# Products of the third chunk later on VectorE, and a longer run of filler products on TensorE, in a chunked linear-attention and two-MoE kernel

## The chip, the cores and the metric

The kernel runs on one core of one Trainium2 chip. The metric is the device time of one execution in microseconds. The kernel before was timed three times: 769.47 us is the median, 769.4 and 771.88 us are the lowest and the highest. The profile comes from an execution of its own that took 767.29 us.

## The reference

Three layers run one after the other. The first is a linear attention with a decaying state; batch 4, 8 heads, 768 positions, head size 48:

```python
for t in range(S):
    cur = np.einsum('bhd,bhe->bhde', u[None] * kt, vt)
    y[:, :, t] = np.einsum('bhd,bhde->bhe', rt, state + cur)
    state = wt[:, :, :, None] * state + np.einsum('bhd,bhe->bhde', kt, vt)
```

The second takes each of the 3072 rows x of 384 numbers:

```python
h = x @ w_in                                   # 384 -> 1024
sm = e / (np.sum(e, axis=-1, keepdims=True) + 1e-09)   # e = exp(h - max h)
solu = h * sm
ln = (solu - mu) / np.sqrt(var + 1e-06) * g_ln
out = ln @ w_out                               # 1024 -> 384
```

The third sends each row to the one of 8 experts with the largest logit: `gate * (max(x @ w1[e], 0) @ w2[e])`.

## The kernel before

The 768 positions are 12 chunks of 64. Loop step g (0 to 13) does three things at once: the six levels of chunk g, in which TensorE makes the 32x32-block score products of a level (L1124), VectorE multiplies the decay into r and k (`decay`, L548), copies the scores out under a mask (`scores`, L569) and halves the table of decays (`pyramid`, L555); the outputs and the state of chunk g-1, and the second layer's first rows of it; and the rest of the second layer and the routing for chunk g-2. Each engine has its own program, written out by hand in this order, and waits on semaphores. An instruction that waits holds up all that stands behind it on its engine. After the loop come 31 tiles of the expert layer.

The bonus of a position is the sum over a head of r times k times u. It is made on VectorE for a whole chunk in three instructions on one buffer, RKR: `product_k` (L518) multiplies r by k, `product_u` (L526) by u, and `bonus` (L533) sums. The buffer is single: SyncE loads the rows of the next chunk into it (`load_rows`, L201) once `bonus` has raised `c0_ready`. GpSimd then spreads the sums over the diagonals of the score tile A (`diagonal`, L336). In step g the products are those of chunk g+1; `product_k` stands at the head of the step, ahead of `decay(g, 0)`. Chunks 0 and 1 have theirs in step 0, chunk 2 in step 1, the first step with all parts of the attention ("first full step").

Steps 0 and 1 also prepare weights. In step 0 TensorE sums the columns of w_out (`column_means`, L1269, first after level 4, then after level 5), and VectorE subtracts them (`centre`, L501), the last of its step 0. In step 1 TensorE turns the result (`wc_transposed`, L1279) and multiplies it with the gate's weights (`logit_weights`, L1289, 8 columns wide), ScalarE rounds it (`wout_high`, L915), and VectorE makes the rest (`wout_low`, L507). Between the levels of chunk 0, where nothing else is ready, TensorE multiplies tiles of ones into a part of PSUM that nobody reads (`warm`, L1106): runs of 8, 8, 8, 9 and 9 products.

On TensorE, level l of a chunk waits for `decay` and `scores` of level l-1. On VectorE `hmax` (L604) waits for the products of `up` (L1212).

Of the kernel before, what the change touches and what calls it, by code (L numbers as in the profile page):

```python
# [10 lines left out]
NG = S // C  # L11
# [27 lines left out]
def build(nc, rkw, rk_rows, v, u_rows, w_in, g_ln, w_out, w_gate, w1, w2, out):  # L39
# [8 lines left out]
    with ctx:  # L48
# [78 lines left out]
        PH = ctx.enter_context(nc.psum_tensor("PH", [P, F], f32))  # L127
# [349 lines left out]
        def _(dve):  # L477
# [36 lines left out]
            def product_k(g):  # L514

                r, k = RKR[:, :, 0:DM], RKR[:, :, DM:2 * DM]
                dve.wait_ge(s["rkr_in"], 16 * (g + 1))
                nc.vector.tensor_tensor(r, r, k, ALU.mult).then_inc(s["z_step"], 1)  # L518
# [9 lines left out]
            def bonus(g):  # L528

                dve.wait_ge(s["z_ready"], g + 1)  # L530
                if g >= 1:
                    dve.wait_ge(s["diag_filled"], g)
                nc.vector.tensor_reduce(C0[:, :].rearrange("p (r h) -> p r h", r=2), RKR[:, :, 0:DM].rearrange("p r (h d) -> p r h d", h=H), AX,  # L533
                                        ALU.add).then_inc(s["c0_ready"], 1)

            def decay(g, l):

                b = 1 << l
                n = g * LV + l
                dve.wait_ge(s["lev_done"], n + 1)  # L540
                if l:
                    dve.wait_ge(s["t_done"], n)
                    dve.wait_ge(s["decayed"], n)
                else:
                    dve.wait_ge(w_chunk_in[g % 2], 16 * (g // 2 + 1))
                rk = view(RKW[g % 2][0:G, 0, 0:1], b, [[W - b, 2], [2 * b, W // 2 // b], [1, b]])
                by = RKW[g % 2][0:G, 2, 0:1] if l == 0 else T[l][:, 0:1]
                nc.vector.tensor_tensor(rk, rk, view(by, 0, [[1, 2], [2, W // 2 // b], [0, b]]), ALU.mult).then_inc(s["decayed"], 1)  # L548
# [8 lines left out]
            def scores(g, l):  # L557

                b = 1 << l
                if g == 0:  # L560
                    dve.wait_ge(s["mask_ready"], 2 * l + 2)
                if l == 0 and g == 0:
                    dve.wait_ge(s["a0_zeroed"], 1)
                elif l == LV - 1 and g == 0:
                    dve.wait_ge(s["diag_merged"], 1)
                elif l == 0:
                    dve.wait_ge(s["diag_filled"], g + 1)
                fence(dve)
                nc.vector.copy_predicated(  # L569
                    view(A[g % 2][:, 0, 0:1], b, [[H * C, 2], [2 * b, W // 4 // b], [1, b]]),  # L570
                    view(MASK[:, l, 0:1].bitcast(u32), 0, [[0, 2], [b, W // 4 // b], [1, b]]),
                    view(PL[:, 0:1], 0, [[512, 2], [b, W // 4 // b], [1, b]])).then_inc(s["lev_copied"], 1)
# [142 lines left out]
            for g in range(NG + 2):  # L715
                t0, t1, p1, c = 2 * g - 2, 2 * g - 1, 2 * g - 3, g - 2
                now, here, last_one = g < NG, 1 <= g <= NG, 2 <= g
                if 1 <= g < NG - 1:
                    product_k(g + 1)
                if now:  # L720
                    decay(g, 0)
                    scores(g, 0)
                    pyramid(g, 0)
                if here:
                    state_scale(g - 1)
                if 1 <= g < NG - 1:
                    product_u(g + 1)
                if now:
                    decay(g, 1)
                if here:  # L730
                    x_low(t0)
                if now:
                    scores(g, 1)
                    pyramid(g, 1)
                if g == 0:
                    product_k(0)
                    product_u(0)
                if here:
                    state_add(g - 1)
                if g == NG + 1:  # L740
                    dve.wait_ge(s["raw_in"], 96)
                    dve.wait_ge(s["h_done"], NT)
                    split(8, 1, 0)(0, 2)
                if last_one:
                    ln_low(p1, 0)
                    ln_low(p1, 1)
                if g == NG + 1:
                    dve.wait_ge(s["sc_ready"], NT)
                    split(8, 1, 0)(2, NP - 1)
                if g == 1:  # L750
                    bonus(2)
                    wout_low(0)
                if now:
                    decay(g, 2)
                    scores(g, 2)
                    pyramid(g, 2)
                if g == 0:
                    bonus(0)
                    win_low(0)
                    win_low(1)  # L760
                if here:
                    if g == 1:
                        wout_low(1)
                    hmax(t0)
                    if g == 1:
                        x_low(t1)
                        solu(t0)
                        logits_low()
                    else:
                        x_low(t1)  # L770
                        if g < NG - 1:
                            bonus(g + 1)
                        solu(t0)
                if now:
                    decay(g, 3)
                    scores(g, 3)
                    pyramid(g, 3)
                if g == 0:
                    win_low(2)
                    win_low(3)  # L780
                if last_one:
                    route1(c)
                if now:
                    decay(g, 4)
                    scores(g, 4)
                    pyramid(g, 4)
                if g == 0:
                    product_k(1)
                    diagonal_merged()
                if here:  # L790
                    ln_low(t0, 0)
                    hmax(t1)
                    ln_low(t0, 1)
                if now:
                    decay(g, 5)
                    scores(g, 5)
                    pyramid(g, 5)
                if here:
                    solu(t1)
                if last_one:  # L800
                    route2(c)
                if g == 0:
                    product_u(1)
                    bonus(1)
                    centre()
# [296 lines left out]
        def _(pe):  # L1102
            def warm(bank, n):

                for _ in range(n):
                    nc.tensor.matmul(bank, ONES[:, :], ONES[:, :].unsqueeze(1).to_broadcast([P, 4, P]), start=True, stop=True)  # L1106
# [247 lines left out]
            for g in range(NG + 2):  # L1354
# [47 lines left out]
                if now:  # L1402
                    levels(g, 3)
                if g == 0:
                    warm(PH[:, 512:1024], 9)
                if g == 1:
                    warm(YP[1], 11)
                if last_one:
# [93 lines left out]
```

## Time and profile before

| what | number |
|---|---|
| median of three timed runs | 769.47 us |
| the profiled execution: its own time / its span | 767.29 / 765.70 us |
| outside the span | 1.59 us |
| TensorE matmul busy | 720.9 us, 94% |
| VectorE, ScalarE, GpSimd busy | 62%, 39%, 38% |
| mean granted TensorE clock | 0.983 |

The busy shares are averages over three different stages: the prologue (steps 0 and 1 up to about 66 us), the chunk loop (to about 410 us) and the expert layer. The granted clock is 1.00 for 2.4 GHz and 0.50 for 1.2 GHz. Times inside the trace are from the start of the span.

### The profile page before, as it was taken

What the parts mean: (1) busy time and instruction counts of PE and PEld (TensorE: products, weight loads), DVE (VectorE), ACT (ScalarE), POOL (GpSimd) and SP (SyncE); (2) the same over time, 40 slices, a digit from 0 to 9 for tenths busy, and PEclk for the clock granted to TensorE, in tenths of its full rate; (3) what the DMA queues carried; (4) which work ended last, traced back from release to release, by engine and by line L of the source; (5) the groups of instructions that cost most, each with busy time, mean ns of one, the idle gap of its engine ahead of it and who ended that gap; (6) DMA issues with size and microseconds to landing.
All of it is one profiled execution on the core that took longest, in us unless ns stands there. A gap on an engine that the chain in (4) does not pass through costs nothing.

```text
span 765.7 us, 25137 instructions
## 1 busy us (share of the span) xinstructions
PE 720.9 (94%) x10104; PEld 632.8 (83%) x10105; DVE 471.5 (62%) x886; ACT 300.8 (39%) x571; POOL 294.4 (38%) x364
## 2 busy tenths in 40 slices
PE   7889999999999999999998879999999999999993
PEld 3587898888888888888877768999999999999993
DVE  6977888988888898888775582384365253400000
ACT  4243334333424343343434423444444444444441
POOL 4410033212132141423323123566566565655552
PEclk9899999999999999999999999999999999999997
DMA  9530215133134413343000644546333433111100
GB/s 337 190 148 2 107 45 167 30 140 126 44 133 140 146 51 121 126 130 122 24 3 34 180 132 141 170 133 205 106 130 120 124 118 121 41 38 42 37 21 10
DMA packets 31513, 81.04 MB, mean 106 GB/s; under 512 B 3770, under 2 KB 15077, under 8 KB 29888
## 3 DMA queue, kind: packets, MB, share of 16 engines
q1 hardware_dynamic: 25472, 63.73, 24.8%
q0 software_dynamic: 5376, 15.20, 6.1%
q8 instruction: 71, 1.16, 0.7%
q10 hardware_dynamic: 576, 0.79, 0.3%
q14 instruction: 18, 0.15, 0.1%
HBM read 68.08 MB, written 13.01 MB: 106 GB/s over the span
## 4 chain that ended last, share of the span: by engine, by line
PE 52%; issue 20%; POOL 16%; DVE 4%; ACT 2%; POOLq 2%; DMA 1%; ACTq 1%; DVEq 0%
PE PM L1245 14%; PE PH L1212 13%; POOL LNT L456 9%; PE PL L1124 8%; POOL out_rows L441 3%; PE PL L1156 3%; POOL RKW L433 2%; PE PL L1349 2%; PE PL L1140 2%; PE PM L1198 2%; PE PL L1184 2%; PE PM L1232 1%; PE PL L1232 1%; PE PH L1326 1%; POOL XT L448 1%
## 5 line engine op out<-in xcount | busy, mean ns | idle before, releaser
L1326 PE MATMUL PH<-WB,XT 128*128 (+1 forms) x558 | 139.5, 403 | 2.1 <-POOL XT L448 1.3
L1349 PE MATMUL PL<-WB,LNT 128*128 (+1 forms) x744 | 138.7, 342 | 2.4 <-POOL LNT L456 2.4
L1349 PEld LDWEIGHTS PL<-WB,LNT 128*128 128x128 f32 x744 | 129.7, 190 | 2.7 <-issue 2.6
L1326 PEld LDWEIGHTS PH<-WB,XT 128*128 128x128 f32 x558 | 103.5, 190 | 25.5 <-issue 2.4
L1212 PE MATMUL PH<-WB,XT 128*128 128x512 f32 x432 | 113.1, 406 | 1.3 <-DVE XT L597 1.0
L1245 PE MATMUL PM<-WB,LNT 128*128 128x394 f32 x576 | 112.1, 347 | 1.1 <-DVE LNT L627 1.1
L698 DVE CAST WB<-RAW 128x512 fp32r<-128x512 f32 x84 | 45.7, 558 | 103.8 <-PE PH L1326 61.9
L456 POOL TENSOR_TENSOR LNT<-HE,LNT 128x512 fp32r<-128x512 f32 x60 | 81.3, 1373 | 66.4 <-ACT HE L1072 66.4
L1245 PEld LDWEIGHTS PM<-WB,LNT 128*128 128x128 f32 x576 | 103.1, 188 | 3.1 <-issue 1.3
L1124 PEld LDWEIGHTS PL<-RKW 48*64 48x64 f32 x4608 | 76.2, 137 | 27.4 <-issue 21.7
L1212 PEld LDWEIGHTS PH<-WB,XT 128*128 128x128 f32 x432 | 79.1, 190 | 18.0 <-DVE XT L597 1.2
L548 DVE TENSOR_TENSOR RKW<-RKW,T 112x1024 f32<-112x1024 f32 x60 | 78.3, 1305 | 22.8 <-PE PL L1124 22.7
L1124 PE MATMUL PL<-RKW 48*64 48x32 f32 x4608 | 84.4, 222 | 7.7 <-DVE A L569 6.8
L373 POOL DMA_INDIRECT xs<-XO,POS x24 | 27.0, 1123 | 140.1 <-DVE POS L674 119.2
L336 POOL TENSOR_TENSOR A<-IDJ,C 128x1024 f32<-128x1024 f32 x12 | 24.4, 2038 | 124.4 <-DVE C L533 124.4
L703 DVE TENSOR_TENSOR WB<-RAW,WB 128x512 fp32r<-128x512 f32 x84 | 69.6, 841 | 0.0
L1058 ACT ACTIVATE EX<-PH 128x1024 f32<-128x1024 f32 x31 | 31.8, 1027 | 87.0 <-PE PH L1326 87.0
L569 DVE COPY_PREDICATED A<-MASK,PL 128x512 f32<-128x512 uint32 x72 | 65.4, 909 | 0.0
L963 ACT ACTIVATE EX<-HE,NMU,RS 128x1024 f32<-128x1024 f32 x24 | 29.8, 1243 | 55.2 <-DVE NMU L622 55.2
L1063 ACT ACTIVATE V<-PL,RKW 128x384 f32<-128x384 f32 x31 | 18.0, 582 | 84.9 <-PE PL L1349 84.9
L441 POOL DMA_INDIRECT out_rows<-V,IDQ x31 | 35.3, 1138 | 27.2 <-POOL IDQ L438 27.2
L448 POOL TENSOR_TENSOR XT<-YS,XT 128x384 fp32r<-128x384 f32 x30 | 32.3, 1077 | 31.0 <-ACT YS L1047 30.9
(173 smaller groups left out, 963.4 us busy)
## 6 DMA issues: line engine op xcount, KB each, us to landing
RAW<-in_w SPq DMA_DIRECT2D x32, 768.0 KB, 4.6
RKW<-in_rkw SPq DMA_DIRECT2D x12, 1024.0 KB, 5.5
RAW<-in_rk_rows SPq DMA_DIRECT2D x12, 768.0 KB, 5.4
RKW<-in_rkw SPq DMA_DIRECT2D x12, 512.0 KB, 6.4
RKW<-xs POOLq DMA_DIRECT2D x29, 193.0 KB, 2.7
V<-in_v SPq DMA_DIRECT2D x12, 384.0 KB, 7.0
RKW<-in_w_in SPq DMA_DIRECT2D x1, 1536.0 KB, 9.4
RAW<-in_w_out SPq DMA_DIRECT2D x1, 1536.0 KB, 16.1
```

The costliest lines, as they stand in the source:

```text
L441: nc.gpsimd.indirect_dma_start(out=out[:, :], out_offset=bass.IndirectOffsetOnAxis(ap=IDQ[q][:, :], axis=0), in_=Y[q % 2][:, :], in_offset ...
L448: nc.gpsimd.tensor_tensor(XST[0][1][:, 0:DM], XFULL, XST[0][0][:, 0:DM].bitcast(f32), ALU.subtract).then_inc(s["xst_split"], 1)
L456: nc.gpsimd.tensor_tensor(HRT[1][:, a], HFULL[:, a], HRT[0][:, a].bitcast(f32), ALU.subtract).then_inc(s["hrt_split"], 1)
L548: nc.vector.tensor_tensor(rk, rk, view(by, 0, [[1, 2], [2, W // 2 // b], [0, b]]), ALU.mult).then_inc(s["decayed"], 1)
L569: nc.vector.copy_predicated(view(A[g % 2][:, 0, 0:1], b, [[H * C, 2], [2 * b, W // 4 // b], [1, b]]), view(MASK[:, l, 0:1].bitcast(u32), 0 ...
L698: nc.vector.tensor_copy(part(slot, n, 0)[:, a], raw(n)[:, a]).then_inc(s["w_part_done"], 1)
L703: return nc.vector.tensor_tensor(part(slot, n, 1)[:, a], raw(n)[:, a], part(slot, n, 0)[:, a].bitcast(f32), ALU.subtract)
L1124: last = nc.tensor.matmul(o, lane(g, 1, hh, q, 2 * pr + j), rt, start=True, stop=True)
L1212: last = nc.tensor.matmul(PH[:, 512 * half:512 * half + 512], XT[m % 2][x][:, k * P:(k + 1) * P], WIN[w][:, k, 512 * half:512 * half + 512 ...
L1245: last = nc.tensor.matmul(X2, LNT[x][:, j * P:(j + 1) * P], WOUT[w][:, j, :], start=(j == 0 and (x, w) == PARTS[0]), stop=(j == KF - 1 and ...
L1326: last = nc.tensor.matmul(PH[:, 512 * half:512 * half + 512], x_of[x][:, k * P:(k + 1) * P], WB[:, at(off, w * WSZ + k * F + 512 * half, 5 ...
L1349: last = nc.tensor.matmul(PL[:, F + 512 * par:F + 512 * par + DM], HRT[x][:, k * P:(k + 1) * P], WB[:, at(off, (2 + w) * WSZ + k * DM, DM) ...
```

## The change

```diff
@@ VectorE, loop over g
-                if 1 <= g < NG - 1:
+                if 2 <= g < NG - 1:
                     product_k(g + 1)
                 if now:
                     decay(g, 0)
...
-                if 1 <= g < NG - 1:
+                if 2 <= g < NG - 1:
                     product_u(g + 1)
                 if now:
                     decay(g, 1)
...
                 if g == 1:
+                    product_k(2)
+                    product_u(2)
                     bonus(2)
                     wout_low(0)
@@ TensorE, loop over g
                 if now:
                     levels(g, 3)
                 if g == 0:
-                    warm(PH[:, 512:1024], 9)
+                    warm(PH[:, 512:1024], 17)
```

No wait and no instruction goes apart from eight ones products that are added; the lines behind the first edit stand two lower in the changed kernel.

VectorE in step 1 before, from `centre` (L501) of step 0 to `bonus` (L533) of chunk 2:

```order
L501 TENSOR_TENSOR RAW<-RAW,PH 128x3072
L518 TENSOR_TENSOR RAW<-RAW 128x2x384
L548 TENSOR_TENSOR RKW<-RKW 112x2x512
L569 COPY_PREDICATED A<-MASK,PL 128x512
L555 TENSOR_TENSOR T<-RKW 112x512
L582 TENSOR_TENSOR ST<-ST,T 112x768
L526 TENSOR_TENSOR RAW<-RAW 128x2x384
L548 TENSOR_TENSOR RKW<-RKW,T 112x2x256x2
```

The same place now, on to `wout_low` (L507):

```order
L501 TENSOR_TENSOR RAW<-RAW,PH 128x3072
L548 TENSOR_TENSOR RKW<-RKW 112x2x512
L569 COPY_PREDICATED A<-MASK,PL 128x512
L555 TENSOR_TENSOR T<-RKW 112x512
L582 TENSOR_TENSOR ST<-ST,T 112x768
L548 TENSOR_TENSOR RKW<-RKW,T 112x2x256x2
L597 TENSOR_TENSOR XT<-PM,XT 128x384
L569 COPY_PREDICATED A<-MASK,PL 128x256x2
L555 TENSOR_TENSOR T<-T 112x256
L589 TENSOR_TENSOR ST<-PL,ST 112x2x8x48
L518 TENSOR_TENSOR RAW<-RAW 128x2x384
L526 TENSOR_TENSOR RAW<-RAW 128x2x384
```

L518, which waits for the rows of chunk 2, and L526 have moved behind `state_add` (L589), so that `decay(1, 0)` stands right behind `centre`.

TensorE in step 0 now, from level 2 of chunk 0 (the line numbers are those of the changed kernel, L1108 for the ones and L1126 for the levels):

```order
L1126 MATMUL PL<-RKW 64x32 x32
L1108 MATMUL PH<-ONES 128x512 x9
L1126 MATMUL PL<-RKW 64x32 x32
L1108 MATMUL PH<-ONES 128x512 x17
L1126 MATMUL PL<-RKW 64x32 x32
```

The run of ones between level 3 and level 4 has 17 products, where it had 9.

## Rows read from the trace of the kernel before

**Rows 1.** The page: busy time, share of the span and instructions by engine.
```profile
PE 720.9 (94%) x10104; PEld 632.8 (83%) x10105; DVE 471.5 (62%) x886; ACT 300.8 (39%) x571; POOL 294.4 (38%) x364
```

**Rows 2.** Windows; start:end, length, five engines' busy us, clock, DMA, GB/s.
```profile
24.10:30.20 6.10, 6.07 (x123) 4.35 (x124) 5.79 (x7) 1.18 (x3) 2.38 (x8) 0.51 0.55 185
43.10:47.30 4.20, 4.17 (x91) 3.81 (x95) 4.20 (x6) 0.63 (x2) 0.00 (x0) 0.59 0.02 4
47.30:57.40 10.10, 10.10 (x192) 9.31 (x183) 6.04 (x7) 4.62 (x4) 1.92 (x1) 1.00 0.72 274
57.40:60.80 3.40, 3.40 (x12) 2.88 (x12) 2.14 (x3) 0.95 (x3) 0.00 (x0) 0.50 0.00 0
66.00:410.00 344.00, 334.03 (x7172) 294.97 (x7172) 294.43 (x578) 129.21 (x255) 89.60 (x115) 1.00 0.27 92
```

**Rows 3.** The chain of waits, prologue; start, us, what.
```profile
34.42 5.24 DMA RAW<-in_rk_rows
...
58.50 3.23 PE PH L1212 x9
```

**Rows 4.** Timeline of VectorE; start, us, instruction, idle before.
```profile
24.02 1.81 DVE L488 TENSOR_TENSOR WB<-RKW,WB 128x768 fp32r<-128x768 f32 x2
...
26.12 1.23 DVE L548 TENSOR_TENSOR RKW<-RKW,T 112x1024 f32<-112x1024 f32 x1 [0.29 <-PE PL L1124]
...
28.83 1.35 DVE L495 COPY_PREDICATED A<-IDJ,A 128x1024 f32<-128x1024 uint32 x1
...
30.62 1.23 DVE L548 TENSOR_TENSOR RKW<-RKW,T 112x1024 f32<-112x1024 f32 x1 [0.43 <-PE PL L1124]
...
34.64 3.35 DVE L501 TENSOR_TENSOR RAW<-RAW,PH 128x3072 f32<-128x3072 f32 x1 [0.25 <-PE PH L1269]
39.68 0.96 DVE L518 TENSOR_TENSOR RAW<-RAW 128x768 f32<-128x768 f32 x1 [1.69 <-DMA RAW<-in_rk_rows]
40.56 1.22 DVE L548 TENSOR_TENSOR RKW<-RKW 112x1024 f32<-112x1024 f32 x1
...
53.28 1.76 DVE L507 TENSOR_TENSOR WB<-RAW,WB 128x1536 fp32r<-128x1536 f32 x1 [3.25 <-ACT WB L915]
...
61.76 1.22 DVE L604 TENSOR_REDUCE NMAX<-PH 128x1 f32<-128x1024 f32 x1 [2.21 <-PE PH L1212]
```

**Rows 5.** Timeline of TensorE, steps 0 and 1.
```profile
10.17 1.14 PE L1124 MATMUL PL<-RKW 48*64 48x32 f32 x64 [0.90 <-DVE A L569]
...
18.95 2.12 PE L1106 MATMUL PH<-ONES 128*128 128x512 bf16 x9
24.14 1.93 PE L1124 MATMUL PL<-RKW 48*64 48x32 f32 x64 [3.07 <-DVE A L569]
26.00 2.93 PE L1269 MATMUL PH<-RAW,HE 128*128 128x384 f32 x4
28.85 1.69 PE L1124 MATMUL PL<-RKW 48*64 48x32 f32 x64
30.47 4.14 PE L1269 MATMUL PH<-RAW,HE 128*128 128x384 f32 x12
...
40.10 1.04 PE L1279 MATMUL PH<-IDENT,RAW 128*128 128x128 f32 x8
43.13 1.44 PE L1124 MATMUL PL<-RKW 48*64 48x32 f32 x64 [1.99 <-DVE A L569]
...
45.19 1.92 PE L1279 MATMUL PH<-IDENT,RAW 128*128 128x128 f32 x8
...
50.66 1.85 PE L1289 MATMUL PM<-WG,EX 128*128 128x8 f32 x16
52.37 2.35 PE L1212 MATMUL PH<-WB,XT 128*128 128x512 f32 x9
```

**Rows 6.** Timeline of GpSimd and VectorE at diagonal(0).
```profile
18.93 3.35 POOL L336 TENSOR_TENSOR A<-IDJ,C 128x1024 f32<-128x1024 f32 x1 [9.20 <-DVE C L533]
20.43 2.93 DVE L548 TENSOR_TENSOR RKW<-RKW,T 112x1024 f32<-112x1024 f32 x1
```

## The prediction

> **What bounds the kernel now.** I read the page's busy shares first [rows 1]: TensorE is busy 94% of the span and leads the chain, so time is won where TensorE waits or runs slow. Then the windows [rows 2]: in the chunk loop, 66 to 410 us, it is busy 334.03 of 344.00 us at full clock. That loop follows the prologue's TensorE work link by link, so I expect whatever the prologue ends earlier to arrive at the end of the span whole. The windows also show three stretches at half clock (0.50): most of 24.1 to 30.2 us, most of 43.1 to 47.3 us, and all of 57.4 to 60.8 us.
>
> The chain of waits [rows 3] leaves TensorE at one place: the load of chunk 2's rows, issued at 34.42, lands 5.24 us later, and only then do L518, L548 and L569 run on VectorE, which release level 1 of chunk 1 on TensorE at 43.13 [rows 5]. The timelines give the two waits that the change aims at: VectorE idles 1.69 us for the load [rows 4]; TensorE idles 1.99 us ahead of 43.13 and 3.07 us ahead of 24.14, both for L569 [rows 5].
>
> **Part 1, the products moved.** On VectorE L518 and its wait stand between `centre`, ending at 34.64 + 3.35 = 37.99, and `decay(1, 0)` at 40.56 [rows 4]. Without them decay can start at 37.99: 2.57 us earlier. L569 would release level 1 near 43.13 - 2.57 = 40.56. But on TensorE the turned weights (40.10 + 1.04 = 41.14, [rows 5]) now end last. Level 1 starts at 41.14 instead of 43.13: **2.0 us**, if nothing else moves. L526 (0.96 us like L518, on the same shape) leaves the way to `decay(1, 1)` too; before, that decay was late by it, but TensorE had other work there, so I count nothing.
>
> What it adds: 2 x 0.96 = 1.92 us between `state_add` and `bonus(2)`. Behind them stand `wout_low(0)`, which before idled 3.25 us for ScalarE, and `decay(1, 2)`, whose level product is far from due on TensorE; the next thing TensorE needs is `hmax`, before which VectorE idled 2.21 us [rows 4]. 3.25 + 2.21 = 5.46 us of cover against 1.92: cost zero, if TensorE's side shrinks by less than the 3.5 us that are left. The next `load_rows` is issued 1.92 us later against the work, behind `c0_ready`; it is due only in step 2, some 25 us on. SyncE's load of chunk 2 stands ahead of it and waits for the state products only. GpSimd's `diagonal(2)` also starts later and may now overlap `wout_low(0)`.
>
> That overlap has a price [rows 6]: L548 beside L336 took 2.93 instead of the 1.23 us of rows 4. So 1.7 us on VectorE are the upper end, zero (no meeting) the lower. I take 1.7 us; 1.92 + 1.7 = 3.6 us is still under 5.46. The Trainium skill, SBUF — State Buffer, section "Who interferes with whom", speaks against this move: a VectorE instruction with both inputs in SBUF and a GpSimd one that reads SBUF exclude each other for a whole instruction. By it the meeting costs up to the length of one L336; the 1.7 us of this trace agree.
>
> **Part 2, eight more ones.** Nine of them took 2.12 us at full clock, 0.235 each, and end at 21.07 [rows 5]. Eight more are 8 x 0.214 to 0.235 = 1.7 to 1.9 us and end at 22.8 to 23.0, ahead of 24.14, where level 4 is released by VectorE: they delay nothing. They cut the idle time from 3.07 to about 1.3 us. The clock was at half when level 4 began [rows 2]. Level 1 of chunk 0 came after 0.90 us of idleness and took the 1.14 us of full clock [rows 5]; level 1 of chunk 1 came after 1.99 us and the clock fell. 1.3 us lies between them; I take it that the clock holds.
>
> At full clock level 4 takes 1.14 instead of 1.93 us, four column means 1.36 (by 12 in 4.14 us) instead of 2.93, level 5 1.14 instead of 1.69. The gain is not their sum of 2.9 us, since VectorE is next. `win_low` (L488) ends at 25.83, so `decay(0, 4)` moves from 26.12 by its wait of 0.29 us [rows 4]; level 5 starts behind `scores(0, 4)` at about 27.8 instead of 28.85 and ends at 28.9; the remaining twelve means end at 28.9 + 4.1 = 33.0 instead of 34.61. VectorE does its merged diagonal (L495) until 28.83 + 1.35 - 0.3 = 29.9 and has no more wait (0.43 us) for level 5. With 0.3 us from the one wait and 0.4 from the other, and 0.25 us of wait ahead of `centre` gone too [rows 4], `centre` ends 1.0 us earlier, at 37.0. TensorE reaches the turned weights 1.5 us earlier, ending at 39.6. With part 1 VectorE releases level 1 at 40.56 - 1.0 = 39.6. Both sides meet there: level 1 starts at 39.6 instead of 43.13, **3.5 us** for the two parts together. Part 2 alone would be worth 1.0 us, because the load would follow `bonus(1)` by its 5.24 us.
>
> **The clock behind it.** With the 1.99 us of idle gone, the fall behind 43.13 should go. It cost level 1 1.44 - 1.14 = 0.3 us and eight turned weights 1.92 - 1.04 = 0.9 us [rows 5]; with the three transposes between them (an estimate of 0.3 us, at the same ratio) 1.5 us. But the clock also fell at 57.4, behind 10.1 us in which TensorE was busy without a gap [rows 2], in a part with the 8-column products of `logit_weights` (16 records in 1.85 us, [rows 5]) and one level. Those light products now stand closer behind one another. A fall there halves the clock for the 3.4 us of the last window [rows 2], and costs up to half of that, 1.7 us. I take it that one new fall, at 1.4 us, replaces the one removed (1.5 us), and that the one at 57.4 stays: 0.1 us gained, between a gain of 2.9 us (none left) and a loss of 3.3 us (two more). The Trainium skill, TensorE: Matmul & The Clock Gate, section "HAM oscillation — how this bites in real kernels", gives idle gaps as what throttles the engine. By gaps alone no fall would be left between 39.6 and hmax, the gain rival A's; the fall at 57.4 had no gap ahead of it, and here the measurement decides.
>
> **Sum.** 3.5 + 0.1 = 3.6 us off the span: 765.7 - 3.6 = 762.1, and with 1.59 us around it 763.7 us for an execution like the profiled one (767.29). The median of the runs is 2.18 us above that execution. I carry the difference over: 769.47 - 3.6 = **765.9 us**.
>
> **The rivals.**
> A. No fall of the clock until `hmax`. Then 3.5 + 1.5 + 1.4 (the nine up products took 3.23 us [rows 3] where 2.35 is usual [rows 5], 0.9 us, and some 0.5 us for the slowed products ahead of them, an estimate) = 6.4 us on TensorE. VectorE would then be level with it: 5.46 - 3.6 = 1.9 us of slack, less what TensorE shrinks by behind level 1, 2.9, leaves it 1.0 us late at the worst. Gain 5.4 to 6.4 us: 763.1 to 764.1. For it: the fall behind 43.13 had a gap. Against it: 57.4 had none.
> B. The ones do not do what they are there for: the clock falls all the same, or would have held without them. Then only part 1 is left, 2.0 us with no clock gain: 767.5 us. For it: 1.3 us of idleness is more than the 0.90 us that did no harm. Against: it is less than half of the 3.07 us that did.
> C. A wait for VectorE takes the place: `wout_low(0)` blocked by GpSimd, the products and `wout_low(1)` together run past the end of the up products. The whole of 3.6 us on the path eats the gain of 3.6: 769.4, no change. It decides only if the 5.46 us of cover are gone, which needs more than rival A's speed.
> D. Slower: the clock stays at half from level 1 through the last up product. Before, it ran from 43.13 to 61.73, 18.6 us, of which 2.9 are the clock's: 15.7 us of work at full clock. Three runs of `logit_weights`, 5.5 us by 1.85 each, hardly lengthen; the other 10.2 us double. Against 2.9 us lost now, that is 7.3 more, less 3.5: 3.8 us slower, 773.3 us. It turns the sign once more than 2 x (2.9 + 3.5) = 12.8 us run at half clock. For it: light products follow each other closely; against: the longest half-clock stretch of the prologue is the one from 24.1 to 30.2, and it began in 3 us of idleness.
>
> **How the numbers follow.** Forecast 0.50; A 0.22; B 0.18; C 0.05; D 0.05. About 2.3 us (0.3%) is what a measurement of this kernel can tell from no change. Faster: the forecast without the 0.02 in which one more fall (1.7 us) leaves it 1.9 us, 0.48; A, 0.22; and 0.03 of B, where a fall also goes: 0.73. Slower: 0.04 of D. The rest, 0.23, is the same. The likeliest case's own range is 764.2 to 767.2 (one fall fewer or more). For 8 in 10 I reach to A below, 762.8, and past B above, 768.8.
>
> **What would show it.** Right: the idle before level 4 at 24.1 us is 1.2 to 1.4 us and the clock 1.00 in 24 to 30 us; no VectorE wait for the chunk 2 rows; L548 starts near 37.0 behind `centre`; level 1 of chunk 1 near 39.6; `hmax` begins near 58.2 and VectorE still idles before it; chunk loop and expert layer as long as before. Wrong: clock 0.50 behind 24 us (B); `hmax` behind VectorE work without idle (C); half clock for over 12 us between 39 and 62 us (D); or a loop whose length changes, which would break the carrying over to the end.

## The result

| kernel | median, us | runs | ratio of the two, 95% interval |
|---|---|---|---|
| before | 769.15 (763.36 to 773.58) | 20 | |
| changed | 761.19 (758.11 to 774.04) | 20 | 0.9908 (0.9888 to 0.9928) |

The change makes the kernel 0.9% faster, 7.1 us by the ratio. I forecast 3.6 us, and a range whose lower end was 762.8 us; the median lies under it. Two later comparisons of the same pair gave 0.9915 and 0.992 (6.5 and 6.2 us), so the gain is 1.7 to 2.0 times the forecast. Executions that took over 1.5% more than the fastest of their kernel are left out of the ratios: one of the changed kernel's 20 (774.04 us), one of e6's 12, and three of e1's 12, the one whose trace is shown below among them.

Both kernels scatter by some 10 us. That scatter turns out to be the subject: an execution's time goes with how long TensorE ran at half clock in it (over the executions tabled further down the correlation is 0.80 for the kernel before, 0.84 for the changed one), and the stretches lie at places that differ from one execution to the next.

The page of the changed kernel; the row answers to [rows 1]:

```profile
PE 716.4 (95%) x10112; PEld 628.7 (83%) x10113; DVE 473.1 (62%) x886; ACT 300.7 (40%) x571; POOL 296.2 (39%) x364
```

Windows of the same trace, with the columns of [rows 2]:

```profile
19.00:36.00 17.00, 14.64 (x341) 9.52 (x333) 16.97 (x19) 4.16 (x8) 9.33 (x13) 1.00 0.56 186
36.00:66.00 30.00, 28.98 (x519) 24.03 (x520) 26.84 (x34) 12.14 (x19) 2.93 (x4) 1.00 0.32 114
66.00:410.00 344.00, 333.90 (x7234) 295.40 (x7228) 292.93 (x574) 131.69 (x260) 96.49 (x120) 1.00 0.26 93
```

The clock is 1.00 from 19 to 66 us, where before three stretches ran at half. The loop's window is as before (333.90 against 334.03 us busy).

TensorE in the prologue; the rows answer to [rows 5] (L1108 ones, L1126 levels, L1271 column means, L1214 up):

```profile
19.32 3.84 PE L1108 MATMUL PH<-ONES 128*128 128x512 bf16 x17
24.52 1.13 PE L1126 MATMUL PL<-RKW 48*64 48x32 f32 x64 [1.36 <-DVE A L569]
25.58 1.56 PE L1271 MATMUL PH<-RAW,HE 128*128 128x384 f32 x4
28.14 1.13 PE L1126 MATMUL PL<-RKW 48*64 48x32 f32 x64 [1.00 <-DVE A L569]
29.21 4.14 PE L1271 MATMUL PH<-RAW,HE 128*128 128x384 f32 x12
...
39.75 1.14 PE L1126 MATMUL PL<-RKW 48*64 48x32 f32 x64
...
52.88 2.35 PE L1214 MATMUL PH<-WB,XT 128*128 128x512 f32 x9
```

VectorE, answering to [rows 4]:

```profile
33.79 3.34 DVE L501 TENSOR_TENSOR RAW<-RAW,PH 128x3072 f32<-128x3072 f32 x1
37.05 1.22 DVE L548 TENSOR_TENSOR RKW<-RKW 112x1024 f32<-112x1024 f32 x1
...
46.87 0.95 DVE L533 TENSOR_REDUCE C<-RAW 128x16 f32<-128x768 f32 x1
48.38 3.06 DVE L507 TENSOR_TENSOR WB<-RAW,WB 128x1536 fp32r<-128x1536 f32 x1 [0.55 <-ACT WB L917]
...
55.26 1.22 DVE L604 TENSOR_REDUCE NMAX<-PH 128x1 f32<-128x1024 f32 x1 [0.22 <-PE PH L1214]
```

GpSimd in the same trace, at `diagonal(2)`:

```profile
47.90 1.92 POOL L336 TENSOR_TENSOR A<-IDJ,C 128x1024 f32<-128x1024 f32 x1 [12.03 <-DVE C L533]
```

`decay(1, 0)` starts at 37.05 behind `centre`, level 1 of chunk 1 at 39.75 with no wait ahead of it (forecast: 37.0 and 39.6), and `hmax` at 55.26 instead of 61.76, 6.5 us earlier. The spans are 765.7 and 757.2 us: 8.5 us apart, of which the prologue holds 6.5. The last 2 us came up in small pieces behind it. From the second `hmax` to the end of the span it is 691.8 us here and 693.8 in the trace of before, but 693.8 and 695.2 in the two later traces of the changed kernel, and 691.6 to 697.7 in all the traces below. So these 2 us are scatter and not the change.

### The profile page after: what moved, and what is told of

The parts are those of the page before. It is cut to its first block, busy times and chain, and to the rows that moved or that the text cites. A ratio compares the mean times of both kernels' runs of the same rounds, so it can differ in the third digit from the quotient of the medians.

```text
span 757.2 us, 25153 instructions
## 1 busy us (share of the span) xinstructions
PE 716.4 (95%) x10112; PEld 628.7 (83%) x10113; DVE 473.1 (62%) x886; ACT 300.7 (40%) x571; POOL 296.2 (39%) x364
## 4 chain that ended last, share of the span: by engine, by line
PE 53%; issue 19%; POOL 16%; DVE 2%; ACT 2%; POOLq 2%; ACTq 0%; DVEq 0%
PE PM L1247 14%; PE PH L1214 13%; POOL LNT L456 9%; PE PL L1126 8%; POOL out_rows L441 3%; PE PL L1158 3%; POOL RKW L433 2%; PE PH L1328 2%; PE PL L1351 2%; PE PL L1142 2%; PE PL L1186 2%; PE PM L1234 2%; PE PM L1200 1%; PE PL L1234 1%; POOL XT L448 1%
## 5 line engine op out<-in xcount | busy, mean ns | idle before, releaser
L1328 PEld LDWEIGHTS PH<-WB,XT 128*128 128x128 f32 x558 | 103.4, 190 | 25.4 <-issue 2.4
L1214 PE MATMUL PH<-WB,XT 128*128 128x512 f32 x432 | 111.8, 402 | 1.9 <-DVE XT L597 1.5
L1126 PEld LDWEIGHTS PL<-RKW 48*64 48x64 f32 x4608 | 74.3, 135 | 23.5 <-issue 16.9
L1214 PEld LDWEIGHTS PH<-WB,XT 128*128 128x128 f32 x432 | 78.1, 188 | 18.4 <-DVE XT L597 1.7
L548 DVE TENSOR_TENSOR RKW<-RKW,T 112x1024 f32<-112x1024 f32 x60 | 78.9, 1314 | 19.6 <-PE PL L1126 19.1
L1126 PE MATMUL PL<-RKW 48*64 48x32 f32 x4608 | 82.1, 221 | 4.6 <-DVE A L569 4.5
L336 POOL TENSOR_TENSOR A<-IDJ,C 128x1024 f32<-128x1024 f32 x12 | 24.4, 2037 | 118.9 <-DVE C L533 118.9
```

The lines of the kernel that those rows point to most:

```text
L1126: last = nc.tensor.matmul(o, lane(g, 1, hh, q, 2 * pr + j), rt, start=True, stop=True)
L1214: last = nc.tensor.matmul(PH[:, 512 * half:512 * half + 512], XT[m % 2][x][:, k * P:(k + 1) * P], WIN[w][:, k, 512 * half:512 * half + 512 ...
L1328: last = nc.tensor.matmul(PH[:, 512 * half:512 * half + 512], x_of[x][:, k * P:(k + 1) * P], WB[:, at(off, w * WSZ + k * F + 512 * half, 5 ...
```

## The experiments

Theory 1 was that the rest of the gain is the clock behind level 1 of chunk 1; theory 2 that it sits in the chunk loop. Theories 3 to 5 were formed as the runs came in. In the diffs "..." stands for lines left out; those of e1, e5, e7, e8, e11, e15 and e16 are against the changed kernel, those of e3, e4 and e6 against the kernel before. Ratios are to the kernel before, measured on the same chip.

| kernel | ones, products | median, us | ratio (95% interval) |
|---|---|---|---|
| e1, e12 | 9, moved | 767.83, 769.77 | 0.9974 (0.9942 to 1.0007), 0.9990 (0.9964 to 1.0016) |
| e2, e13 | 17, old place | 765.49, 765.68 | 0.9967 (0.9944 to 0.9990), 0.9965 (0.9934 to 0.9997) |
| e9, e14: the changed kernel | 17, moved | 763.67, 761.09 | 0.9915 (0.9887 to 0.9944), 0.9920 (0.9886 to 0.9955) |
| e10: the kernel before | 9, old place | 769.17 | 0.9988 (0.9963 to 1.0012) |
| e3 | before, idle filled | 767.38 | 1.0000 (0.9975 to 1.0025) |
| e4 | before, light run mixed | 768.02 | 0.9990 (0.9965 to 1.0014) |
| e5 | 13, moved | 765.01 | 0.9955 (0.9930 to 0.9980) |
| e6 | 17, old place, idle filled | 767.09 | 0.9971 (0.9941 to 1.0002) |
| e7 | changed, two more products | 762.60 | 0.9927 (0.9902 to 0.9952) |
| e8 | changed, wout_low first | 765.53 | 0.9950 (0.9931 to 0.9969) |
| e11, e16 | 21 + 3, moved | 762.78, 760.01 | 0.9893 (0.9869 to 0.9916), 0.9910 (0.9878 to 0.9941) |
| e15 | changed, VectorE busy | 764.33 | 0.9976 (0.9947 to 1.0006) |

### Each part alone

Products moved, nine ones:

```diff
-                    warm(PH[:, 512:1024], 17)
+                    warm(PH[:, 512:1024], 9)
```

> The products moved as in the change, nine ones as before. Theory 1 (the miss is the clock: the idle time ahead of level 1 of chunk 1 at 43.1 us made the clock fall once, and what stands where on the time line made it fall again at 57.4, so that an earlier start removes both): level 1 about 2.0 us earlier, no fall behind it, 3.5 to 5 us faster than before; the clock still falls ahead of level 4 of chunk 0. Theory 2 (the miss lies in the chunk loop, which got about 2 us shorter between its traces, and is no matter of the prologue): hmax 2.0 us earlier, 2.0 to 2.5 us faster.

Measured: 0.9974, which is 2.0 us, in an interval from 4.5 us faster to 0.5 us slower. The trace has half clock in nearly all of 25 to 35 us, and again behind 52 us. Windows of that trace:

```profile
25.00:35.40 10.40, 9.83 (x137) 6.65 (x138) 9.44 (x14) 0.08 (x1) 2.90 (x10) 0.51 0.45 153
39.00:52.30 13.30, 11.63 (x313) 11.03 (x305) 11.68 (x12) 5.00 (x8) 0.00 (x0) 1.00 0.26 84
52.40:66.00 13.60, 13.60 (x106) 11.72 (x106) 7.75 (x7) 3.85 (x6) 1.92 (x1) 0.50 0.37 140
```

This execution shows neither the 3.5 to 5 us of theory 1 nor the 2.0 us that both theories had in common: level 1 of chunk 1 starts at 45.35 us and `hmax` at 67.09, both later than in the first trace of before. The ratio alone can't tell 2.0 us from none; e12 below gives 0.8 us, with an interval that reaches both. From 39.0 to 52.3 us the clock held, and then fell with no idle time ahead of it. This is the fall among the light products that I had weighed, only four times as long.

Ones alone (products at the old place, 17 ones):

> Seventeen ones, the products where they were before. The load of chunk 2's rows follows bonus(1), so level 1 of chunk 1 comes 1.0 us earlier and still has idle time ahead of it. Theory 1: the fall ahead of level 4 goes, the one behind level 1 of chunk 1 stays: 1 us faster, up to 2.4 if the fall at 57.4 goes. Theory 2: 1.0 us.

Measured: 0.9967, 2.5 us (0.8 to 4.3 by the interval); forecast for this part alone was 1.0. The trace is free of half clock up to 66 us and keeps the wait for the rows. TensorE:

```profile
24.15 1.13 PE L1124 MATMUL PL<-RKW 48*64 48x32 f32 x64 [1.35 <-DVE A L569]
...
41.26 1.14 PE L1124 MATMUL PL<-RKW 48*64 48x32 f32 x64 [1.78 <-DVE A L569]
```

Together the parts bring 0.8 to 0.9%, alone 0.1 to 0.3% and 0.3%, which makes 0.4 to 0.6%. Together they are worth more than their sum (6.3 against 0.5 and 3.1 us by the means of all executions, further down).

### Filler at the other places

The kernel before with nine ones in the idle time ahead of level 1 of chunk 1:

```diff
                 if g == 1:
                     wc_transposed(0)
+                    pe.wait_ge(s["y_copied"], 2)
+                    warm(YP[1], 9)
```

> The kernel before with nine ones on TensorE in the 2 us in which it waits ahead of level 1 of chunk 1; no wait is shortened. Theory 1: the fall behind 43.5 us goes, 1.5 us faster (and up to 1.4 more if the fall at 57.4 goes with it). Theory 2: no change, under 0.5 us.

Measured: 1.0000. The clock held behind the filled place and fell at 57.3 all the same, and in this trace the filler only costs: the column means ran at half clock, and nothing was left to fill.

```profile
24.26 1.14 PE L1124 MATMUL PL<-RKW 48*64 48x32 f32 x64 [3.07 <-DVE A L569]
...
29.76 5.93 PE L1269 MATMUL PH<-RAW,HE 128*128 128x384 f32 x12
...
42.65 2.11 PE L1106 MATMUL PL<-ONES 128*128 128x512 bf16 x9
44.68 1.14 PE L1124 MATMUL PL<-RKW 48*64 48x32 f32 x64
```

The twelve means took 5.93 us, against 4.14 in the first trace [rows 5]; TensorE reached the place of the former wait too late to wait there, and level 1 stood behind 2.1 us of ones. Over its 12 executions e3 had less half clock than the kernel before (the table of all executions below), which would fit ones that save time in some executions and cost as much in others; no run shows it.

Five ones among the light products:

```diff
                 if g == 1:
+                    warm(PH[:, 512:1024], 5)
                     logit_weights(2)
```

> The kernel before with five ones (1.1 us) between level 2 of chunk 1 and the third run of the 8-column products. Theory 1 in the form that light work makes the clock fall at 57.4: that fall goes, which gives back 1.4 us against 1.1 us added, 0 to 0.5 us faster. Theory 2, or that the fall depends on idle time only: 1.1 us slower.

Measured: 0.9990, 0.8 us faster, in an interval from 2.7 us faster to 1.1 us slower, which holds both expectations. The trace has no fall at 57, but one at 51.3, ahead of the ones. One sample doesn't show that the ones took the later fall away. This run decides nothing.

The kernel before with 17 ones and seven in the idle time:

```diff
                 if g == 1:
                     wc_transposed(0)
+                    pe.wait_ge(s["y_copied"], 2)
+                    warm(YP[1], 7)
...
-                    warm(PH[:, 512:1024], 9)
+                    warm(PH[:, 512:1024], 17)
```

> The kernel before with 17 ones and seven more ones in the 1.8 us of idleness ahead of level 1 of chunk 1; the products stay where they were, so no wait is shortened by them. If what moving the products adds on top of the ones (some 4 us by the medians) is mostly the clock behind a filled gap, this run is 2 to 3 us faster than the ones alone, near 763 us. If it is the wait itself and what follows from it, this run equals the ones alone, 765 to 766 us.

Measured: 0.9971, the same as the ones alone (0.9967, 0.9965). In its trace the ones leave 0.23 us of idle time ahead of level 1. This speaks against theory 1: a filled gap ahead of level 1 of chunk 1 is worth nothing that can be measured, and filling it does not bring what the moved products add.

### How many ones

```diff
-                    warm(PH[:, 512:1024], 17)
+                    warm(PH[:, 512:1024], 13)
```

> The changed kernel with 13 ones behind level 3 of chunk 0 instead of 17: TensorE idles 2.2 us ahead of level 4 instead of 1.36. Theory 3 (nine ones leave a half-clock stretch of 6.8 to 10.2 us in most executions, as the four traces with nine show, and 17 leave none): 13 lie between, with the stretch in part of the executions, 1 to 2 us slower than the changed kernel. Rival: any filler does it, same time as the changed kernel (760 to 762 us).

Measured: 0.9955, 3.6 us over the first ratio of the changed kernel and 2.7 to 3.1 over the other two; its interval is clear of the first one's and meets those of the other two. The one trace is free of half clock up to 66 us, with 2.20 us of idleness ahead of level 4. The direction fits theory 3, the trace doesn't show the stretch.

More filler, 21 ones and three behind the first column means:

```diff
                 if g == 0:
-                    warm(PH[:, 512:1024], 17)
+                    warm(PH[:, 512:1024], 21)
...
                 if g == 0:
                     column_means(0)
+                    warm(PH[:, 512:1024], 3)
```

> The changed kernel with 21 ones instead of 17 and three more behind the first column means, so that TensorE idles only 0.5 us ahead of level 4 and 0.4 us ahead of level 5 of chunk 0. If 17 ones leave a fall at 23 to 33 us in part of the executions (as one trace with 17 ones showed), this run is up to 1 us faster than the changed kernel and has no fall there. If not, the same.

> The kernel with 21 and 3 ones once more. If fuller filling takes away falls that the changed kernel still has in part of its executions: 1 us faster than the changed kernel beside it. If those falls come from the light products behind 39 us: the same.

Measured: 0.9893 and 0.9910. On the same chips the changed kernel stood at 0.9915 and 0.9920. Both differences point the same way, 1.7 and 0.8 us, well inside the intervals. Neither trace has half clock before 66 us. It may be the better kernel; that isn't shown.

### The cover on VectorE

Two more multiplications ahead of `product_k(2)`, results not used:

```diff
                 if g == 1:
+                    for x in XO:
+                        nc.vector.tensor_tensor(x[:, :, 0:DM], U.unsqueeze(1).to_broadcast([P, 2, DM]),
+                                                U.unsqueeze(1).to_broadcast([P, 2, DM]), ALU.mult)
                     product_k(2)
```

> The changed kernel with two more multiplications of the same shape (2 x 0.95 us, results not used) ahead of product_k(2). The trace of the changed kernel leaves VectorE 0.55 us of wait ahead of wout_low(0) and 0.22 us ahead of hmax. If the cover of the moved products is used up, as that shows, 1.0 to 1.3 us slower than the changed kernel; if there is still the cover of the forecast (1.9 us and more), no change.

Measured: 0.9927, 0.5 to 1.5 us over the changed kernel's ratios, within the intervals, so it decides between neither expectation. Its trace had two falls behind 48 us and so a slower TensorE; VectorE idled 1.81 us ahead of `hmax` and no time was lost there. `wout_low(0)` began 0.16 us ahead of L336 on GpSimd here: it took its 1.75 us, and L336 took 3.36 us. In the changed kernel's first trace L336 began first and took 1.92 us, and `wout_low(0)` took 3.06. The cover of the moved products is thin in executions without a fall (0.22 us in the first trace) and ample in those with one.

```profile
50.11 1.75 DVE L507 TENSOR_TENSOR WB<-RAW,WB 128x1536 fp32r<-128x1536 f32 x1
50.27 3.36 POOL L336 TENSOR_TENSOR A<-IDJ,C 128x1024 f32<-128x1024 f32 x1 [14.30 <-DVE C L533]
...
58.99 1.22 DVE L604 TENSOR_REDUCE NMAX<-PH 128x1 f32<-128x1024 f32 x1 [1.81 <-PE PH L1217]
```

`wout_low(0)` ahead of the products and the bonus:

```diff
                 if g == 1:
+                    wout_low(0)
                     product_k(2)
                     product_u(2)
                     bonus(2)
-                    wout_low(0)
```

> The changed kernel with wout_low(0) ahead of the products and bonus of chunk 2 instead of behind them, so that diagonal(2) on GpSimd doesn't meet it. In the trace of the changed kernel wout_low(0) took 3.06 us instead of 1.75. But it then waits for ScalarE from 45 to 48 us with the products behind it: VectorE would come 0.5 to 1.5 us late to hmax. Slower by that if VectorE sets hmax; if TensorE does, no change.

Measured: 0.9950, 2.3 to 3.2 us over the changed kernel. But its trace says nothing on the order: it is the one trace with 17 ones in which the clock fell at 26 us. The stretch that the ones are there to prevent came all the same:

```profile
24.14 1.14 PE L1126 MATMUL PL<-RKW 48*64 48x32 f32 x64 [1.35 <-DVE A L569]
25.58 2.44 PE L1271 MATMUL PH<-RAW,HE 128*128 128x384 f32 x4 [0.31 <-ACT RAW L898]
27.94 1.93 PE L1126 MATMUL PL<-RKW 48*64 48x32 f32 x64
29.81 5.67 PE L1271 MATMUL PH<-RAW,HE 128*128 128x384 f32 x12
```

VectorE idled 0.68 us ahead of `hmax` there, so it wasn't the bound in this execution. How much of the 2.3 to 3.2 us is the order stays open.

### Second and third samples

> The changed kernel itself once more. Theory 4 (in every kernel the granted clock falls at places of the prologue that differ from one execution to the next, and the change shifts how often): a second sample, again 0.5 to 1.1% under the kernel before, and its trace need not be free of falls before 62 us. If the 0.9% of the first comparison was partly luck, this one comes out nearer to 0.5%.

> The kernel before itself, as a control and for a second trace: ratio 1.00 with an interval of some 0.2%. Theory 4: the trace has falls in 23 to 35 us again (6.8 or 10.2 us at half clock) and one to three in 39 to 62 us, not at the same places as in the first trace.

The control came out at 0.9988, the changed kernel at 0.9915. The second trace of before shows where much of the miss lies. The kernel before, second trace, TensorE and then VectorE:

```profile
20.39 2.12 PE L1106 MATMUL PH<-ONES 128*128 128x512 bf16 x9
25.58 1.93 PE L1124 MATMUL PL<-RKW 48*64 48x32 f32 x64 [3.08 <-DVE A L569]
...
32.16 5.71 PE L1269 MATMUL PH<-RAW,HE 128*128 128x384 f32 x12
...
45.11 1.14 PE L1124 MATMUL PL<-RKW 48*64 48x32 f32 x64
...
37.92 3.35 DVE L501 TENSOR_TENSOR RAW<-RAW,PH 128x3072 f32<-128x3072 f32 x1 [1.84 <-PE PH L1269]
41.19 0.95 DVE L518 TENSOR_TENSOR RAW<-RAW 128x768 f32<-128x768 f32 x1
```

The stretch at half clock lasted through the twelve column means, 5.71 us, not 4.14. So `centre` waited 1.84 us for TensorE (0.25 in [rows 4]), and when it ended the rows of chunk 2 had landed: L518 follows with no wait, where the first trace had 1.69 us. Level 1 of chunk 1 has no wait either, and starts 2.0 us later than in the first trace; 1.4 of these were there ahead of the place of the change, as level 4 of chunk 0 starts at 25.58 and not at 24.14. In such an execution there is nothing for the moved products to remove. The same kernel took 767.29 us in the execution behind the forecast and 772.49 here. The first lies 1.9 us under the median of 769.15, the second is the slowest of its 12.

Two windows of it, and two of the changed kernel's second trace (763.58 us):

```profile
39.00:48.00 9.00, 7.61 (x258) 7.05 (x252) 9.00 (x9) 3.60 (x7) 0.00 (x0) 1.00 0.08 31
52.50:66.20 13.70, 13.70 (x105) 11.69 (x105) 5.45 (x5) 3.51 (x5) 1.03 (x1) 0.50 0.32 130
```

```profile
47.00:50.70 3.70, 3.70 (x12) 2.73 (x11) 3.15 (x2) 2.37 (x2) 1.92 (x1) 0.54 1.02 348
54.00:57.50 3.50, 3.50 (x11) 2.83 (x10) 1.84 (x2) 0.87 (x3) 0.00 (x0) 0.52 0.00 0
```

The changed kernel also has falls behind 47 us, two in its second and third trace, none in its first. They stand behind the second run of `logit_weights` and the third, with no gap ahead.

> The products moved and nine ones, a second sample. Its first trace had 23.9 us at half clock before 66 us. Theory 4: again 0.1 to 0.4% under the kernel before, and falls in 23 to 35 us; whether there are any behind 39 us is open.

Measured: 0.9990, and 10.2 us at half clock ahead of 36 us, with no wait ahead of level 1 again.

> Seventeen ones, products at the old place, a second sample. Theory 5 (what the two parts are worth together is: the stretch at half clock ahead of 36 us, which nine ones leave at 6.8 or 10.2 us and 17 mostly take away, and behind it the wait for chunk 2's rows, which shows on TensorE only when that stretch is short): ratio to the kernel before 0.995 to 0.997, its trace has idle time of 1.8 us ahead of level 1 of chunk 1. If its first sample was unlucky, 0.993.

> The changed kernel, a third sample beside the ones alone on the same chip. Theory 5: 1.5 to 2 us faster than the ones alone (no wait for the rows). The first samples stood 4 us apart; if that is real, something besides the wait is in it.

Measured: 0.9965 and 0.9920 on one chip, 3.5 us apart (medians 4.6). The luck of single samples is an unlikely reason for the whole: four ratios, two of each, stand at 0.9965 to 0.9967 against 0.9915 to 0.9920, and the first comparison at 0.9908. Theory 5 had 1.5 to 2 us.

VectorE busy at the old place, results not used:

```diff
                 if 2 <= g < NG - 1:
                     product_k(g + 1)
+                if g == 1:
+                    nc.vector.tensor_tensor(XO[1][:, :, 0:DM], U.unsqueeze(1).to_broadcast([P, 2, DM]),
+                                            U.unsqueeze(1).to_broadcast([P, 2, DM]), ALU.mult)
```

> The changed kernel with one more multiplication of the shape of product_k (results not used) at the old place of product_k, which keeps VectorE busy for 0.96 us but waits for no load. Theory 5: level 1 of chunk 1 comes 0.8 to 1.0 us later than in the changed kernel, with as much idle time ahead of it, and the kernel is some 1 us slower. If only the wait for the load mattered: no change.

Measured: 0.9976, 4.3 us over the changed kernel beside it by the ratios, 3.2 by the medians, where 1 us was expected. So 0.96 us of VectorE's time at this place, with no load to wait for, undoes as much as the old place of the products did, and the load is not the only reason. Its trace shows the mechanism only in part: level 1 starts at 39.88, 0.43 us idle ahead of it, and 3.4 us behind the end of `centre`, where the changed kernel has 2.6; then the same two falls as in the changed kernel's second trace, and `hmax` at 58.49. The two traces do not compare well: e15's is from the second fastest of its 12 executions (761.91 us), e14's from the second slowest (765.62 us).

```profile
36.43 0.95 DVE L721 TENSOR_TENSOR XO<-RAW 128x768 f32<-128x768 f32 x1
37.30 1.22 DVE L548 TENSOR_TENSOR RKW<-RKW 112x1024 f32<-112x1024 f32 x1
...
58.49 1.23 DVE L604 TENSOR_REDUCE NMAX<-PH 128x1 f32<-128x1024 f32 x1 [2.18 <-PE PH L1217]
```

### All traces side by side

Times from the start of the span, in us. "Half, early" is the time at half clock up to 36 us, "half, late" from 36 us to `hmax` or to the end of a stretch that began ahead of it, both read from windows of half a microsecond.

| trace | ones | products | half, early | level 1 of chunk 1 | half, late | hmax |
|---|---|---|---|---|---|---|
| before, first | 9 | old | 6.8 | 43.1 | 6.8 | 61.8 |
| before, second (e10) | 9 | old | 10.2 | 45.1 | 13.7 | 66.8 |
| e3 | 9 | old | 6.8 | 44.7 | 3.4 | 61.8 |
| e4 | 9 | old | 10.2 | 43.6 | 3.4 | 61.7 |
| e1 | 9 | moved | 10.2 | 45.4 | 13.7 | 67.1 |
| e12 | 9 | moved | 10.2 | 45.1 | 6.8 | 63.7 |
| e2 | 17 | old | 0 | 41.3 | 0 | 56.8 |
| e13 | 17 | old | 0 | 42.2 | 10.2 | 62.0 |
| e6 | 17 | old | 0 | 42.8 | 3.4 | 59.9 |
| changed, first | 17 | moved | 0 | 39.8 | 0 | 55.3 |
| changed, second (e9) | 17 | moved | 0 | 39.4 | 6.8 | 58.0 |
| changed, third (e14) | 17 | moved | 0 | 39.9 | 6.8 | 58.5 |
| e7 | 17 | moved | 0 | 40.4 | 6.8 | 59.0 |
| e8 | 17 | moved | 6.8 | 45.3 | 13.6 | 64.5 |
| e15 | 17 | moved | 0 | 39.9 | 6.8 | 58.5 |
| e5 | 13 | moved | 0 | 40.7 | 0 | 56.2 |
| e11, e16 | 21 + 3 | moved | 0, 0 | 41.0, 40.8 | 0, 0 | 56.5, 56.3 |

The column "half, early" is what the ones do: six of six traces with nine have it, one of nine with 17, none of three with more or with 13. The two traces of before have `hmax` at 64.3 on average, the three of the changed kernel at 57.3: 7.0 us, near the measured gain of 6.2 to 7.1 us. Counted from level 4 of chunk 0, which leaves out what came ahead of the change, it is 6.5 us: 3.9 from level 4 of chunk 0 to level 1 of chunk 1 (19.3 to 15.4), and 2.6 from there to `hmax` (20.2 to 17.6). These are two and three traces, and within each kernel they scatter by over 3 us.

### All executions side by side

Every execution has its span and its mean granted clock on record. Twice the span times what the clock lacks to 1.00 is its time at half clock, without the start, where the clock column reads 1.00 at either speed. Means over the executions that the ratios count:

| kernel | ones | products | executions | at half clock, us (95% interval) | time, us |
|---|---|---|---|---|---|
| before | 9 | old | 127 | 28.4 (27.3 to 29.4) | 768.4 |
| e1, e12 | 9 | moved | 21 | 27.7 (25.4 to 30.1) | 767.9 |
| e3 | 9, idle filled | old | 12 | 23.0 (20.9 to 24.9) | 767.8 |
| e2, e13 | 17 | old | 24 | 18.3 (16.4 to 20.3) | 765.3 |
| e6 | 17, idle filled | old | 11 | 19.1 (15.6 to 23.0) | 766.3 |
| changed, e9, e14 | 17 | moved | 43 | 15.1 (13.5 to 16.9) | 762.1 |
| e11, e16 | 21 + 3 | moved | 17 | 13.9 (12.0 to 15.8) | 761.0 |
| e15 | 17 | moved, VectorE busy | 12 | 22.5 (19.9 to 25.2) | 764.4 |

Within one kernel an execution with 1 us more at half clock takes 0.35 us more, all kernels pooled. That it must stay under 0.5 is an estimate: a stretch at half clock does half of its work. At 0.35 to 0.5 the 13.3 us that the changed kernel has less at half clock are worth 4.7 to 6.7 of its 6.3 us. The ones alone do most of this; the moved products without them do nothing that the intervals tell. Between the ones alone and the changed kernel lie 3.2 us of time and 3.2 us at half clock, worth 1.1 to 1.6; with the wait of 1.8 us that is the difference. (The kernels ran on three and more chips; e13 and e14, on one chip, have 18.6 and 15.5 us at half clock and are 3.1 us apart.) And e15 has 7.0 us more at half clock than e14 on the same chip (15.5), worth 2.5 to 3.5 us: which covers its loss of 2.9 us by the means. All 18 traces also have 8 to 18 us at half clock behind 70 us, around 450 us and from about 740 us on; neither edit is near them.

## Why the prediction was wrong, step by step

- **The moved products.** The mechanism was right where the wait exists: level 1 of chunk 1 at 39.75 against 39.6 forecast. Its size was read from a trace in which the load ended last. In the second trace of before, and in both with products moved and nine ones, TensorE ended last. The part alone brought 0.1 to 0.3%, 0.8 to 2.0 us, with intervals that reach both zero and the 2.0 us forecast.
- **The eight ones.** Right in kind: they delay nothing (end at 23.2, level 4 at 24.5), 1.36 us of idleness is left (forecast 1.3), the clock stays at 1.00 to 36 us. "Part 2 alone would be worth 1.0 us" measured 2.5 to 2.7, though the intervals reach down to 0.8 and 0.2. The sum took the half-clock stretch as ending at 30.2 us, ahead of the twelve means at 4.14; in five of six traces with nine ones (all but the one I had) they took 5.7 to 5.9 us, 1.6 us more, and in all three of these with the products at the old place the rows' load was hidden besides. In the sum of both parts this did little harm: level 1 of chunk 1 came 3.9 us nearer to level 4 of chunk 0, on the average of the traces, where 3.5 was forecast.
- **The clock behind level 1. This is the term of the sum that failed: 0.1 us.** That one new fall replaces the one removed and the one at 57.4 stays described two of the changed kernel's three traces well: two falls in its second and third, `hmax` at 58.0 and 58.5 where 58.2 was forecast. The first trace has none. But the forecast held this against a single trace of before, and before's second has 13.7 us at half clock there. From level 1 of chunk 1 to `hmax` the traces give 20.2 us before and 17.6 now on average, 2.6 us and not 0.1; over the whole span the executions have 28.4 us at half clock before and 15.1 now, on average. Why the clock falls less often when TensorE and VectorE are on time stays open.
- **The sum carried over.** For an execution like the profiled one I forecast 763.7 us. The three profiled executions of the changed kernel took 758.8, 763.6 and 765.6 us, 762.7 on average. Part of the miss is in the last line: 2.18 us were added since the median stood over the profiled run, as if that difference had nothing to do with the change. At least part of it has: the profiled execution had about 26 us at half clock, the 127 of before 28.4 on average, and 2.4 us at half clock are worth about 1 us.
- **Cover and collision.** `wout_low(0)` took 3.06 instead of 1.75 us, beside L336 on GpSimd: 1.3 us, forecast up to 1.7. VectorE kept 0.22 us ahead of `hmax` without a fall; the forecast had it up to 1.0 us late there. The rule of the Trainium skill on the shared ports (SBUF — State Buffer, "Who interferes with whom"), that a VectorE instruction with two inputs in SBUF contends with a GpSimd one that reads SBUF, held here and in e7, where GpSimd paid instead (3.36 against 1.92 us); and the cover was enough.
- **The clock rule.** By the reading of gaps alone (the Trainium skill, TensorE: Matmul & The Clock Gate, "HAM oscillation — how this bites in real kernels") no fall had to be left behind 39.6. The runs bear out the trace against it: in e1, e9, e12 and e14 the clock fell at 47 to 52.5 us, behind 7.6 to 10.2 us in which TensorE was busy without a gap at 1.00.
- **Rivals.** A happened in one trace of three, with `hmax` 6.5 us earlier where A had 5.4 to 6.4. B (no effect of the ones) is refuted by e1 and e12 beside the changed kernel. C did not occur. D, half clock from level 1 through the last up product, did not occur either. The nearest are the second trace of before and that of e1, with 13.7 us at half clock up to the last up product, but from 52 us on; they took 772.5 and 772.7 us, where D had 773.3.

**What stays open.** With 17 ones, the place of the products is worth 3.2 us by the means of all executions (some 2 to 4.5 within the noise), and the wait it removes 1.8. The rest is covered by the 3.2 us less at half clock. What is not shown is why the clock falls more often when VectorE comes some 1 to 2 us later to `decay(1, 0)`, as with the products at the old place and in e15. Idle time on TensorE ahead of level 1 is a plausible reason; but e6 filled it and had no less half clock (19.1 us) than the ones alone (18.3), while e3, with nine ones, had less (23.0 against 28.4) and was no faster.

## What to carry to other kernels

Take the size of a term from two or three traces of the kernel before, not one, when its timed runs scatter by more than the effect sought: this one scatters by 10 us, and one trace tells little of how long the clock is down on average. Where every execution's mean clock is known, compare these means first; they told more here than 18 traces. Where the median stands off the profiled execution, ask what the difference is made of before adding it to a forecast. And two edits on one path can each be worth little alone when each uncovers the other's limit: with the products at the old place, VectorE waited for the load in one of four traces with nine ones and in all three with 17.

## What the runs showed of the hardware that I had not expected

- By the clock column, the same program had 13.6 and 23.9 us at half clock before 67 us in two executions, 5.2 us apart in time.
- The clock column is silent on the start. It reads 1.00 there in all 18 traces, but in the first trace of before the second run of eight ones took 1.90 us, in the second 3.51 us, and level 0 ahead of it 1.14 and 1.93 us. Eight of the 18 have this longer start, some with nine ones and some with more.

```profile
7.38 1.90 PE L1106 MATMUL PH<-ONES 128*128 128x512 bf16 x8
```

```profile
8.19 3.51 PE L1106 MATMUL PH<-ONES 128*128 128x512 bf16 x8
```

- TensorE's clock fell in work without idle time: at 52.5 us in the second trace of before, behind 17 us at 1.00, the last 10.2 of them busy throughout, among products 8 columns wide, and stayed at half for 13.7 us.
- In the outputs of chunk 0 (L1156) TensorE stands still between two groups of products with nothing that the profile names as the reason: 0.57 to 1.10 us in the traces with 17 ones and the clock at 1.00 there, 1.09 to 1.67 us in those with nine but for the first trace of before (0.62). The load of chunk 2's rows is not what makes them long: in the long pauses it has ended (a DMA share of 0.00 to 0.03 in e1, e3, e4, e10 and e12), in the short ones it is under way (0.65 to 1.05). The cause stays open.
